# Block attention before two mixtures of experts: TensorE's order in a step, the capacity's conversion, and the start of the weight pieces

### Which function is being tuned?

```python
def _attn_ref(q, k, v):                       # q, k, v: (4, 8, 576, 64)
    q_c, k_c, v_c = (x.reshape(B, H, S // 64, 64, D) for x in (q, k, v))
    scores = scale * np.matmul(q_c, k_c.transpose(0, 1, 2, 4, 3))
    scores = scores - np.max(scores, axis=-1, keepdims=True)
    attn = np.exp(scores)
    attn = attn / (np.sum(attn, axis=-1, keepdims=True) + 1e-09)
    return np.matmul(attn, v_c).reshape(B, H, S, D)

def _moe_ref(x, w_gate, w_output_gate, w1, w2):   # x: (2304, 512), 8 experts, F = 1024
    logits = x @ w_gate
    e_idx = np.argmax(logits, axis=1)
    # gate_w: softmax of logits at e_idx; eom = sigmoid(x @ w_output_gate)
    for e in range(E):
        mask = e_idx == e
        ye = np.maximum(x[mask] @ w1[e], 0.0) @ w2[e]
        out[mask] = gate_w[mask, None] * eom[mask, e, None] * ye

# _moe2_ref: the same without the output gate; each expert takes at most
# `capacity` (576) rows in order, and the rows beyond it stay zero
```

### What was edited?

In the loop of each step, TensorE takes the turn of xrow behind the product with v, and the product with the gate weights (for the tile before, whose aT is there) between the turn of q or k and the product with v. ScalarE's copies change their order to match. LAG goes from 4 to 10: ScalarE and GpSimd take the eight first weight pieces in steps 10 to 17 in place of 4 to 11, and the loads are issued in steps 7 to 14 in place of 1 to 8. VectorE waits for the constants only before its tables; the capacity is converted in the routing.

```diff
--- before.py
+++ after.py
@@ -43,7 +43,7 @@
     ROW = D + E
     NQ = NT // 2
     FIRST = PX
-    LAG = 4
+    LAG = 10
     SKIP = 4096
     SCALE = float(DH) ** -0.5
     assert S % CHUNK == 0 and N % (2 * P) == 0 and D == BANK and DH == CHUNK and F == 2 * BANK
@@ -393,8 +393,8 @@
                     load_k((t + 6) // 2)
                 if -1 <= t and t + 3 < NT:
                     load_v(t + 3)
-                if 1 <= t < FIRST + 1:
-                    load_first(t - 1)
+                if LAG - 3 <= t < LAG - 3 + FIRST:
+                    load_first(t - LAG + 3)
             for i in range(FIRST, 2 * PX):
                 load_first(i)
 
@@ -610,26 +610,16 @@
                 nc.scalar.copy(wh[:, i], ring[:, i % RING]).then_inc(wh_here, 1)
 
             for t in range(-3, NT + 2):
+                if 0 <= t < NT:
+                    act.wait_ge(pT_done, t + 1)
+                    if t >= 1:
+                        act.wait_ge(o_done, t)
+                    nc.scalar.copy(pT[:, :, :], ps_pT[:, :].rearrange("p (g c) -> p g c", g=G)).then_inc(pT_here, 1)
                 if 2 <= t:
                     act.wait_ge(lgT_done, t - 1)
                     if t >= 3:
                         act.wait_ge(lg_done, t - 2)
                     nc.scalar.copy(lgT[:, :], ps_lgT).then_inc(lgT_here, 1)
-                if 1 <= t < NT + 1:
-                    act.wait_ge(aT_done, t)
-                    if t >= 2:
-                        act.wait_ge(lgT_done, t - 1)
-                    nc.scalar.copy(aT[:, :, :], ps_aT[:, :].rearrange("p (c t) -> p c t", c=DC)).then_inc(aT_here, 1)
-                if 0 <= t < NT:
-                    act.wait_ge(pT_done, t + 1)
-                    if t >= 1:
-                        act.wait_ge(o_done, t)
-                    nc.scalar.copy(pT[:, :, :], ps_pT[:, :].rearrange("p (g c) -> p g c", g=G)).then_inc(pT_here, 1)
-                if -1 <= t < NT - 1:
-                    act.wait_ge(sub_done, t + 2)
-                    if t >= 0:
-                        act.wait_ge(pT_done, t + 1)
-                    nc.scalar.activation(probs[:, :, :, :], shifted[:, :, :, :], ACT.Exp).then_inc(exp_done, 1)
                 if t < NT - 3:
                     n = t + 3
                     act.wait_ge(turned, n + 1)
@@ -642,6 +632,16 @@
                         else:
                             last = nc.scalar.copy(paired(kT[0:DH, :, :], w), pair)
                     last.then_inc(even_here, 1)
+                if -1 <= t < NT - 1:
+                    act.wait_ge(sub_done, t + 2)
+                    if t >= 0:
+                        act.wait_ge(pT_done, t + 1)
+                    nc.scalar.activation(probs[:, :, :, :], shifted[:, :, :, :], ACT.Exp).then_inc(exp_done, 1)
+                if 1 <= t < NT + 1:
+                    act.wait_ge(aT_done, t)
+                    if t >= 2:
+                        act.wait_ge(lgT_done, t - 1)
+                    nc.scalar.copy(aT[:, :, :], ps_aT[:, :].rearrange("p (c t) -> p c t", c=DC)).then_inc(aT_here, 1)
                 if LAG <= t < LAG + FIRST:
                     round_first(t - LAG)
 
@@ -699,14 +699,13 @@
         @block.vector
         def _(dve):
             dve.wait_ge(s_const, 2)
-            dve.wait_ge(s_w, 48)
             nc.vector.tensor_copy(iota_f[:, :], iota_i[:, 0:NTAB])
             nc.vector.tensor_copy(iota_b[:, :, :], iota_i[:, :].unsqueeze(2).to_broadcast([P, P, NH2]))
             nc.vector.tensor_scalar_add(below[:, :], before[:, :], -1.0)
             nc.vector.tensor_copy(ones_b[:, :], ones[:, :])
             nc.vector.tensor_copy(values[:, :, :], token_i[:, :, :])
-            nc.vector.tensor_reduce(pick[:, :], ident[:, :].rearrange("p (c j) -> p j c", c=DC)[:, 0:2 * E, :], AX.X, ALU.add)
-            nc.vector.tensor_copy(cap_f[:, :], cap_i[:, 0:1]).then_inc(s_tables, 1)
+            nc.vector.tensor_reduce(pick[:, :], ident[:, :].rearrange("p (c j) -> p j c", c=DC)[:, 0:2 * E, :], AX.X,
+                                    ALU.add).then_inc(s_tables, 1)
 
             for t in range(-3, NT + 2):
                 if -1 <= t < NT - 1:
@@ -860,6 +859,9 @@
                                                     in1=middles[:, 0:MT], op0=ALU.mult, op1=ALU.add))
                 link(nc.vector.scalar_tensor_tensor(out=schedule[m][:, 0:MT], in0=middles[:, 0:MT], scalar=256.0,
                                                     in1=pieces[:, 0:MT], op0=ALU.mult, op1=ALU.add))
+                if m == 0:
+                    dve.wait_ge(s_w, 48)
+                    link(nc.vector.tensor_copy(cap_f[:, :], cap_i[:, 0:1]))
                 link(nc.vector.tensor_scalar(padding[:, :], slot_n[:, :], 0.0, float(SKIP), ALU.is_equal, ALU.mult))
                 link(nc.vector.tensor_scalar(ps_gather, slot_n[:, :], -1.0, 0.0, ALU.add, ALU.max))
                 nc.vector.scalar_tensor_tensor(out=ps_scatter, in0=padding[:, :], scalar=-1.0,
@@ -1045,14 +1047,6 @@
                                 last = nc.tensor.matmul(ps_s[cols, par, g, :], qT[rows, j % QS, g, own], kT[rows, g, own],
                                                         start=True, stop=True)
                     last.then_inc(s_done, 1)
-                if 1 <= t < NT + 1:
-                    pe.wait_ge(x_here, t)
-                    if t >= 2:
-                        pe.wait_ge(lgT_here, t - 1)
-                    for c in range(DC):
-                        last = nc.tensor.transpose(ps_aT[:, c * P:(c + 1) * P],
-                                                   xrow[:, (t - 1) % XS, c].rearrange("p e d -> p (e d)"), ident[:, :])
-                    last.then_inc(aT_done, 1)
                 if 0 <= t < NT:
                     pe.wait_ge(exp_done, t + 1)
                     if t >= 1:
@@ -1075,6 +1069,13 @@
                             last = nc.tensor.transpose(b01[:, e * BANK + g * P:e * BANK + (g + 1) * P],
                                                        src[:, n // 2 % QS, g, e].rearrange("p w d -> p (w d)"), ident[:, :])
                     last.then_inc(turned, 1)
+                if 2 <= t:
+                    pe.wait_ge(s_w, 48)
+                    pe.wait_ge(aT_here, t - 1)
+                    for c in range(DC):
+                        last = nc.tensor.matmul(ps_lgT[c * P // DC:(c + 1) * P // DC, :], wgate1[:, c, :], aT[:, c, :],
+                                                start=True, stop=True)
+                    last.then_inc(lgT_done, 1)
                 if 0 <= t < NT:
                     pe.wait_ge(pT_here, t + 1)
                     pe.wait_ge(v_in[t % VS], 64 * (t // VS + 1))
@@ -1088,19 +1089,20 @@
                                 last = nc.tensor.matmul(ps_o[cols, par, g, :], pT[rows, g, cols],
                                                         vin[rows, t % VS, half, g, :], start=True, stop=True)
                     last.then_inc(o_done, 1)
+                if 1 <= t < NT + 1:
+                    pe.wait_ge(x_here, t)
+                    if t >= 2:
+                        pe.wait_ge(lgT_here, t - 1)
+                    for c in range(DC):
+                        last = nc.tensor.transpose(ps_aT[:, c * P:(c + 1) * P],
+                                                   xrow[:, (t - 1) % XS, c].rearrange("p e d -> p (e d)"), ident[:, :])
+                    last.then_inc(aT_done, 1)
                 if 2 <= t:
                     pe.wait_ge(s_tables, 1)
                     pe.wait_ge(lgT_here, t - 1)
                     if t >= 3:
                         pe.wait_ge(lg_here, t - 2)
                     nc.tensor.matmul(ps_lg, lgT[:, :], pick[:, :], start=True, stop=True).then_inc(lg_done, 1)
-                if 1 <= t < NT + 1:
-                    pe.wait_ge(s_w, 48)
-                    pe.wait_ge(aT_here, t)
-                    for c in range(DC):
-                        last = nc.tensor.matmul(ps_lgT[c * P // DC:(c + 1) * P // DC, :], wgate1[:, c, :], aT[:, c, :],
-                                                start=True, stop=True)
-                    last.then_inc(lgT_done, 1)
 
             for m in range(2):
```

### What does the profiler show before the change?

How to read it: one execution, slowest core, us unless ns; L and a number is a source line. 1 busy time by engine, 2 the same in 40 slices (tenths; PEclk the granted TensorE clock), 3 DMA queues, 4 the chain that set the end, 5 groups by cost and what they waited for, 6 DMA issues and landing times.

```text
span 680.8 us, 14880 instructions
## 1 busy us (share of the span) xinstructions
PE 605.3 (89%) x4126; PEld 492.3 (72%) x4127; DVE 439.8 (65%) x1014; ACT 185.1 (27%) x241; POOL 404.3 (59%) x274
## 2 busy tenths in 40 slices
PE   3888874799999999999999469999999999999593
PEld 3676653688888888888888347888888888888482
DVE  3877857559879999978999564544543454543331
ACT  2687742022231222224314300022024200233220
POOL 1136413393798449798986811663576771669961
PEclk9999995899999999999999659999999999999797
DMA  9899970488466235566564511432434541246610
GB/s 209 221 288 295 245 227 31 157 310 276 155 223 231 77 134 181 168 217 213 208 220 153 159 33 32 155 123 85 168 127 154 190 146 63 104 155 214 229 47 39
DMA packets 81997, 113.33 MB, mean 166 GB/s; under 512 B 30553, under 2 KB 48985, under 8 KB 81840
## 3 DMA queue, kind: packets, MB, share of 16 engines
q1 hardware_dynamic: 67616, 86.00, 40.3%
q0 software_dynamic: 7840, 24.64, 10.4%
q10 hardware_dynamic: 6512, 2.30, 1.3%
HBM read 94.05 MB, written 20.08 MB: 168 GB/s over the span
## 4 chain that ended last, share of the span: by engine, by line
PE 75%; DVE 8%; issue 5%; DMA 4%; ACT 3%; POOL 2%; POOLq 1%; ACTq 1%; DVEq 0%; SPq 0%
PE b L1151 20%; PE b L1153 20%; PE b L1152 20%; PE b L1173 5%; PE b L1146 2%; PE b L1075 2%; PE b L1053 2%; POOL wl L460 2%; DMA out<-y,sidx 1%; DMA ring<-in_moe_w 1%; PE b L1063 1%; DVE kT L731 1%; DVE xrow L742 1%; DMA cap_i<-in_capacity 1%; ACT wh L662 1%
## 5 line engine op out<-in xcount | busy, mean ns | idle before, releaser
L460 POOL TENSOR_TENSOR wl<-ring,wh (+1 forms) x128 | 302.7, 2395 | 31.1 <-ACT wh L662 26.4
L662 ACT CAST wh<-ring 128x1024 f32 (+1 forms) x112 | 113.2, 1048 | 394.7 <-PE b L1153 301.2
L1151 PE MATMUL b<-wh,xTh 128*128 x320 | 131.5, 411 | 5.6 <-DVE xTl L894 3.8
L1151 PE MATMUL b<-wh,hTh 128*128 x320 | 130.7, 409 | 1.2 <-DVE hTl L909 1.2
L1153 PE MATMUL b<-wl,xTh 128*128 x320 | 127.8, 399 | 0.0
L1152 PE MATMUL b<-wh,xTl 128*128 x320 | 127.7, 399 | 0.0
L1153 PE MATMUL b<-wl,hTh 128*128 x320 | 127.2, 398 | 0.0
L1152 PE MATMUL b<-wh,hTl 128*128 x320 | 127.1, 397 | 0.0
L963 DVE SCALAR_TENSOR_TENSOR unread<-b,gates,wg_rows 128x512 f32<-128x512 f32 x144 | 99.3, 746 | 0.0
L879 DVE TENSOR_SCALAR h<-b 128x512 f32<-128x512 f32 x80 | 55.5, 697 | 55.7 <-PE b L1153 54.4
L918 DVE TENSOR_SCALAR sidx<-b 128x1 int32 (+1 forms) x38 | 6.2, 162 | 115.2 <-PE b L1153 60.0
(11 more groups left out here) (170 smaller groups left out, 646.8 us busy)
## 6 DMA issues: line engine op xcount, KB each, us to landing
ring<-in_moe_w SPq DMA_DIRECT2D x128, 512.0 KB, 3.3
vin<-in_v SPq DMA_DIRECT2D x72, 64.0 KB, 4.2
x<-xrow POOLq DMA_DIRECT2D x18, 256.0 KB, 5.5
out<-zeros SPq DMA_DIRECT2D x18, 256.0 KB
qin<-in_q SPq DMA_DIRECT2D x6, 512.0 KB, 6.7
kin<-in_k SPq DMA_DIRECT2D x6, 512.0 KB, 6.3
wg_rows<-in_moe_w_gate ACTq DMA_DIRECT2D x1, 2048.0 KB, 7.4
qin<-in_q SPq DMA_DIRECT2D x2, 384.0 KB, 5.6
```

The source lines that it names most:

```text
L460: nc.gpsimd.tensor_tensor(low, src, high.bitcast(F32), ALU.subtract).then_inc(wl_here, 1)
L662: nc.scalar.copy(dst, ring[:, i % RING]).then_inc(wh_here, 1)
L1151: nc.tensor.matmul(dst, high, weights(wh, *wt), start=start, stop=False)
```

### What were the times without the change?

| | |
|---|---|
| median of 3 executions | 685.4 us (684.64 to 685.54) |
| profiled execution, span | 680.8 us |
| TensorE busy in the span | 605.3 us (89%) |
| attention loop, first turn of q or k to last gate product | 5.58 to about 104.3 us |
| VectorE, one 128x512 pass: smax, shifted, xrow | 0.69 us each |
| VectorE, both halves of qT or kT | 1.39 us |
| VectorE, sum, reciprocal, logits | 0.17, 0.21, 0.16 us |
| TensorE, scores, turn of probs, turn of q or k, product with v, turn of xrow | 0.62, 0.44, 0.87, 0.63, 0.63 us |
| TensorE, product with pick, product with gate weights | 0.33, 0.40 us |
| ScalarE, pT, aT, exp, qT or kT, lgT, one cast of a weight piece | 0.59, 0.59, 0.64, 1.23, 0.27, 1.03 us |
| GpSimd, low part of one piece | 2.38 us |
| granted TensorE clock, 28 to 100 us; 100 to 120 us; 120 to 130 us | 1.00; 0.55; 0.70 |
| DMA, 60 to 80 us; 80 to 100 us | 295 GB/s; 219 GB/s |

### Did it help?

The edit saved 1.2% of the run time.

The kernel with the change takes 676.52 us (median of 4 executions, 675.50 to 677.25) against 685.47 us (684.64 to 686.78). The ratio is 0.988, 95% interval 0.9855 to 0.9905: about 8.2 us faster by the ratio, 8.95 us by the medians. The forecast was 678.4 us.

What follows compares the result with a forecast made beforehand. The prediction took VectorE's own work to bound the changed loop step at 4.25 to 4.3 us. Gains of 5.2 us (steps), 1.2 us (last steps) and 1.85 us (start), less 1.2 us, gave 678.4 us, range 675.8 to 681.8 us.

Steps and rivals of the forecast that it cites:

- The ring of the step: Attention loop: moving the turn of xrow out of the dependence ring cuts steps from 4.63 us to about 4.25 to 4.3 us.
- What is left of the step: Attention loop after the change: VectorE's own work, five passes of about 0.69 us plus small ones, with gaps 4.25 to 4.3 us.
- The casts: ScalarE's rounding of weight pieces in eight loop steps: each 1.03 us cast delays the lgT copy, making 4.63 us 4.77 us.
- the six that lose their cast: Six attention-loop steps whose weight-piece cast moves to later steps: forecast to gain about 0.5 us each.
- its last term: Loop: 1.2 us taken off the gain for weight pieces meeting q, k, v loads at a quicker pace and casts near the end.
- The sum: Whole kernel: gains of 5.2 us in steps, 1.2 us in last steps, 1.85 us at start, less 1.2 us.
- The end of the loop: Last steps, without a turn of q or k: three at about 3.35 us in place of 3.78 us, gaining 1.2 us.
- The start: Before the loop: VectorE builds its tables during the load instead of waiting for the capacity, giving back 1.85 us.
- Behind the loop: After the attention loop: work bound by TensorE, forecast to start earlier by the same amount that the loop gains.

### Why was the prediction right in the time, and where its account was wrong?

**The main cause.** The new order makes a step of the loop short, and the later weight pieces leave the memory traffic that a short step needs. Each alone gives little. The new order alone measured 0.9991 (0.9964 to 1.0019), the later pieces alone 0.9971, the capacity converted later alone 0.9976; the three gains sum to 4.2 us of 685, and the whole change gives 8.2 us (0.988). Order and capacity with the pieces still early gave 0.9972. (No run has order and later pieces without the capacity's move.) With the same kernel and the early loads cut to an eighth, but all casts and low parts in place, steps 7 to 11 fell to 4.33 us, from between 4.9 and 6.4 us, and the last xrow started at 91.7 us in place of 97.9 us, where the whole change has it (92.0 us). It is the bytes of the early pieces that held the loop, through the loads of v: the product with v waited 7.3 us in five steps with the pieces early, and not at all for a load with the short ones.

**The ring of the step: right.** The forecast was that the turn of xrow, out of its place ahead of the turn of probs, leaves the ring and that 4.63 us become 4.25 to 4.3 us. Measured 4.33 us in each step from 3 to 14.

**What is left of the step: wrong in its cause.** The forecast took the step for VectorE's own work, passes and gaps of 4.25 to 4.3 us. VectorE's own work is about 4.0 us: the two first steps, which have no logits to copy, take 3.92 us, and 3.98 and 3.99 us with a pass of 0.17 us added. From step 3 on the step is a ring again: turn of probs 0.63, turn of q or k 0.89, conversion 1.4, sum, reciprocal and xrow 1.1, copy of the logits 0.17 us, with 0.14 us to the turn of probs, which waits for that copy since the logits lie in the columns that it writes. VectorE waits 0.3 to 0.4 us per step, and 0.17 us of added work per step cost nothing in steps 3 to 12. That the forecast's gaps, put too high, brought its sum near the ring's 4.33 us is luck.

**The casts: right for the cost, wrong for what moving them is worth.** With the old order a cast costs 0.14 us per step wherever it stands (4.62 and 4.76 us, pieces moved alone). In the new order it costs nothing while conversions run: 4.33 us with and without. So "the six that lose their cast" gain by the order and not by losing it. Yet moving the pieces was worth 6 us in the new order, by the start of the last xrow at 97.9 and 92.0 us, since their loads moved too.

**The step of the prediction that failed** is its last term: the weight pieces were taken as a risk of the change, a charge of 1.2 us because they "now meet q, k and v loads at a quicker pace". For the loads the sign was wrong: in the new order their new place was worth about 6 us of loop. (The same charge was also for the casts near the end, and that half was real, about 0.8 us: against the kernel with short early loads the last three steps took 10.9 us in place of 10.5, and the stretch behind them 5.1 us in place of 4.65.) In their old place 512 KB per step come on top of some 1 MB of q, k, v and x. At a step of 4.33 us the queue then falls back step by step. The product of tile 9 started 4.9 us after its v was issued, with 5.1 us from issue to landing; with the later pieces it had 9.0 us. In the new place the first is issued at 53.0 us and only three of the eight fall together with loads of q and k, the last of which goes out at 64.1 us; the time from the issue of v to its product goes down to 6.1 us (tile 14) and no product with v has to wait for its load. The rate read in the profile before (295 GB/s at 60 to 80 us) was the sign that the shorter step could not be had for these bytes. The right time came out since the sum was made for the whole change, which has both halves.

**The sum: its total was partly luck.** The forecast was 1.85 us at the start, 5.2 us in the steps, 1.2 us in the last ones and 1.2 us off, 7.0 us in all. The two profiles differ by 1.4 us at the start, 6.6 us in steps 1 to 14 and 0.5 us in the last three; 0.9 us go behind the last xrow, 0.6 us up to the first h and 0.2 us up to the end: 6.7 us. Of the 6.6 us, 0.8 us are steps 1 and 2, shorter than forecast, and 0.5 us are step 10 of the kernel before, 5.28 us with a stop of TensorE of 1.23 us that no part of the change was aimed at. So terms that were too small and too large cancel.

The Trainium skill, in DMA: Bandwidth & Descriptors, section Queues, rings and completion order, says that the sync engine's loads share one ring on each of the same 16 DMA engines, consumed in order. The trace fits this, though it does not show the rings: at 40 to 80 us the loads of v, behind a weight piece each, took 5.1 us to land, in place of 4.1 us with the whole change, and were issued later as well.

**The end of the loop: less than half of it came.** The forecast was 3.35 us for each of the last three steps in place of 3.78 us, 1.2 us in all. They take 3.76, 3.67 and 3.44 us, 0.5 us less than before. And from the last xrow to the first operation on all logits it takes 5.1 us in place of 4.1 us: the chain there holds a cast of ScalarE (0.75 us of it) ahead of the copy of lgT, at 92.6 to 93.8 us. With the pieces early this stretch took 4.9 us, with short early loads or the new order alone 4.65 us; so some 0.5 us belong to the new order and up to 0.4 us to late casts.

**The start: right in size, not as a gain by itself.** Converting the capacity later was forecast at 1.85 us. It put xrow 0 ahead by 1.4 us in the whole change and by 2.3 us alone. Alone, all of it was gone at xrow 9, behind a stop of 0.84 us ahead of a turn of q, one of 1.20 us inside a product with v, and a stretch at a granted clock of 0.58. What caused the stops isn't shown.

**Behind the loop: almost as forecast.** Of 8.5 us at xrow 17, 6.9 us are left at the first h. Beside the 0.9 us just named, 0.6 us go while TensorE runs at half its clock, 0.2 us of them ahead of the first products and 0.4 us in them: its granted clock is 0.5 in the routing, and the first products take 0.43 us each until 126.1 us before, 3.3 us after they began, and until 119.7 us now, 4.2 us after. At the end of the span 6.7 us are left. The timed difference is 1.5 to 2.3 us more than that of the two profiles, because the profiled execution of the kernel before was one of its quick ones: about 682.5 us by its span, where the median is 685.47 us. The later pieces alone, whose loop was only 0.4 us shorter than in that trace, gave 2.0 us in the totals. What stays open is why the executions of the kernel before differ so much. That loops limited by loads vary more from one execution to the next would fit (48 executions of before lie within 9.3 us, 4 of the whole change within 1.8 us), but no run here shows it.

### What carries over to other kernels?

When a dependence ring is cut, ask at once what the next limit is at the new pace, memory traffic first: bytes per step divided by the forecast step, against the rate that the profile already shows. Here 1.57 MB in 4.33 us (four tiles of 256 KB and a piece of 512 KB) would have been 363 GB/s for eight steps, and the profile had 273 to 295 where it was full. A wait that the profile gives to "issue", ahead of an instruction that reads loaded data, is to be held against the issue and landing times of that load. And an early load of data that nobody needs for 60 us can be moved to where other loads run out; here that gave 2.0 us while the step was long, and some 6 us of loop when it was short.

### What did the runs show of the hardware that was not expected?

A VectorE operation on 128x16 elements with both inputs in SBUF took 0.17 us in most steps and 2.25 and 1.98 us in two, each time ending with a GpSimd operation on 128x1024 that had begun 0.13 and 0.44 us ahead of it. The loop's own VectorE passes, which take one input from PSUM, kept their 0.69 us beside the same GpSimd work. The Trainium skill has this in SBUF — State Buffer, section Who interferes with whom: an operation of VectorE with two SBUF inputs and one of GpSimd that reads SBUF hold a shared read port for the whole instruction, and the second to issue is blocked. The trace agrees, with those numbers.

The same kernel shows a stop of TensorE for 1.99 us between the first weight load and the first product of one group, which the profile gives to no one, with DMA at 300 GB/s (72 to 76 us), and a granted clock of 0.79 and 0.78 in the two stretches of 4 us from there. Stops inside a group, with nothing named, are in the profiles of the kernel before (1.23 us), of the later pieces alone (1.50 us) and of the later capacity alone (1.20 us) too, and not in that of the whole change. What TensorE waited for isn't shown.
